# A mixture-of-experts kernel on one core: the router's 24 small products of a tile, in one run or in four groups

## The chip, the cores and the metric

The kernel runs as one launch on one core of a Trainium2 chip. The core has five engines that run side by side, each with its own queue of instructions, and that meet through semaphores: TensorE (PE, matrix products; its weight loads are shown apart as PEld), VectorE (DVE), ScalarE (ACT), GpSimd (POOL) and SyncE (SP, which here issues DMAs). The metric is the time of an execution on the device, in microseconds (us); lower is better. The kernel before takes 1327.91 us, the median of three runs.

## The reference

```python
# 1. attention-like recurrence over 768 positions, 4 batches x 8 heads x 48 columns  -> x [3072, 384]
# 2. dense feed-forward (moe_*):
a = x @ w_a; b = x @ w_b                 # 384 -> 1536
x2 = (a * b) @ w_out                     # 1536 -> 384
# 3. routed feed-forward (moe2_*), 8 experts, one per token:
logits = x2 @ w_gate                     # 384 -> 8
expert_idx = np.argmax(logits, axis=1)
gate_w = softmax(logits)[expert_idx]
for e in range(8):
    out[mask_e] = gate_w * (relu(x2[mask_e] @ w1[e]) @ w2[e])
```

All arrays are float32. The change touches only how `logits` is placed among the work of step 2.

## The kernel before

Three stages follow each other: the recurrence (`attention`), then in `experts` the dense feed-forward and the routed one. The middle stage is the place of the change.

**Tiles and steps.** The 3072 tokens are six tiles T = 0 to 5 of 512 tokens. The 1536 hidden columns are twelve blocks f = 0 to 11 of 128. One step n = 12 T + f computes one block of one tile: `products(n)` on TensorE makes a and b (18 matmuls of 128x128 by 128x512, L1524; each float32 value is split in a high and a low part, so that three fast products stand for one exact one), ACT copies a out of its PSUM bank (`asb`, L1243), DVE multiplies it with b (`pr`, L1431), ACT takes the high part (`ph`, L1249), POOL the low part (`pl`, L1331), and `project(n)` on TensorE adds the block's part to x2 (9 matmuls, `m_x`, L1538). The queue of TensorE in step n is written out by hand: `products(n)`, then `project(n - 2)`, so that the other engines have two steps for what lies between.

**Router work of the tile before.** While tile T is computed, the results of tile T-1 are routed. All of it sits at fixed steps f of tile T: at f = 1 ACT copies x2 of tile T-1 from PSUM to `xt` (L1221, semaphore `x2_out`); at f = 3 (`L_STEP`) TensorE computes the logits (L1559), and DVE chooses the expert (`choose`, `C_STEP` = 3, L1392 to L1405); at f = 4 ACT takes the exponentials; at f = 5 TensorE computes ranks (L1565, L1566); at f = 6 to 9 it transposes the rows back (3 small matmuls each, L1552), and at f = 8 to 10 it transposes the next tile's x (4 each, L1545).

**The logits.** `logits(T)` is 12 calls of `pe.matmul`: for each k = 0, 1, 2 (128 of the 384 columns) and each i = 0 to 3 (128 of the 512 tokens), with `xt` as the stationary 128x128 operand and `wgs`, 128x8, as the moving one. These are plain float32, and each call becomes two weight loads and two matmuls: the trace shows 24 small products. They stand in one run between `products(n)` and `project(n - 2)` of step f = 3, and the last one raises `lg_done`, for which `choose` waits. The logits of the last tile have no tile behind them and run after the last step.

**Waits.** TensorE's own waits in this stage are for `prod_done` (a bank is free again), `pl_done` (the low part is there), `x2_out` and `xl_done`. Names in the profile: `m_a`, `m_b`, `m_x`, `m_tr` are the PSUM banks `m1_a`, `m1_b`, `m1_x2` and `m1_tr`; `WH`, `WL` are the weights' high and low parts, `xh`, `xl` (or `early`, for even tiles) those of x.

Of the kernel before, what the change touches and what calls it, by code (L numbers as in the profile page):

```python
# [15 lines left out]
P = 128  # L16
# [15 lines left out]
NE, FE = 8, 1024  # L32
KD = DM // P
NF = FF // P
NFE = FE // P
TT = 4
# [11 lines left out]
FIRST_PARTS = 9  # L48
FIRST = [n for n in range(WPC) if (n % 2 == 0 if n < 12 else n < 15)]
WORDER = FIRST + [n for n in range(WPC) if n not in FIRST]  # L50
L_STEP = C_STEP = 3
EXP_STEP = 4
K_STEP = P_STEP = 5
ROW_STEPS = (6, 7, 8, 9)
# [980 lines left out]
def experts(nc, sems, arena, places, early, earlier, wg, w1, w2, tri, ident, consts, x_d, xs_d, out):  # L1035
    meta_d = nc.dram_tensor("meta_scratch", [NE * NTOK, 2], F32).ap()
    ctx = ExitStack()
    with ctx:
# [16 lines left out]
        wgs = sbt(ctx, "wgs", [P, KD, NE])  # L1055
        xt = sbt(ctx, "xt", [P, KD, TW])
# [40 lines left out]
        s = {n: sem("e_" + n) for n in names}  # L1097
# [7 lines left out]
        TILES = NT // TT  # L1105
        STEPS = TILES * NF
# [4 lines left out]
        def logits_of(T):  # L1111

            return ap_[1][:, 0:TT * NE] if T == TILES - 1 else trp[:, DM:DM + TT * NE]
# [396 lines left out]
        def _(pe):  # L1510
# [5 lines left out]
            def products(n):  # L1516
                T, f = divmod(n, NF)
                if n > 1:
                    pe.wait_ge(s["prod_done"], n - 1)
                for dst, w in ((ap_[n % 2], wa_), (bp_[n % 2], wb_)):  # L1520
                    i = 0
                    for k in range(KD):
                        for A, B in ((WH, xh), (WH, xl), (WL, xh)):
                            last = pe.matmul(dst[:, 0:TW], w(A, k, f), B[T % 2][:, k, :], start=(i == 0), stop=(i == 8))  # L1524
                            i += 1
                last.then_inc(s["ab_filled"], 1)

            def project(n):
                T, f = divmod(n, NF)
                if n < STEPS - 1:  # L1530
                    pe.wait_ge(s["pl_done"], n + 1)
                else:
                    pe.wait_ge(s["last_low"], 1)
                for d in range(KD):
                    if T and f == 0:
                        pe.wait_ge(s["x2_out"], (T - 1) * KD + d + 1)
                    for i, (A, B) in enumerate(((ph, WH), (pl, WH), (ph, WL))):
                        last = pe.matmul(x2p[d][:, 0:TW], wo_(B, f, d), A[:, n % 3, :], start=(f == 0 and i == 0), stop=(f == NF - 1 and i == 2))  # L1538
                    if f == NF - 1 and d < KD - 1:
                        last.then_inc(s["x2_filled"], 1)  # L1540
                last.then_inc(s["mm3_done"], 1)

            def transpose_x(T, k, bank):
                for t in range(TT):
                    last = pe.transpose(bank[:, t * P:(t + 1) * P], xin[T % 2][:, t, k * P:(k + 1) * P], idn[:, :])  # L1545
                last.then_inc(s["tr_filled"], 1)

            def transpose_rows(T, i):

                bank = RB[i] if T == TILES - 1 else trp  # L1550
                for k in range(KD):
                    last = pe.transpose(bank[:, k * P:(k + 1) * P], xt[:, k, i * P:(i + 1) * P], idn[:, :])  # L1552
                last.then_inc(s["rt_filled"], 1)

            def logits(T):
                for k in range(KD):
                    pe.wait_ge(s["x2_out"], T * KD + k + 1)
                    for i in range(TT):
                        last = pe.matmul(logits_of(T)[:, i * NE:(i + 1) * NE], xt[:, k, i * P:(i + 1) * P], wgs[:, k, :], start=(k == 0 and i == 0), stop=(k == KD - 1 and i == TT - 1))  # L1559
                last.then_inc(s["lg_done"], 1)  # L1560

            def ranks(T):
                pe.wait_ge(s["one_hot"], T + 1)
                R, n = ranks_of(T), TT * NE
                last = pe.matmul(R[:, 0:n], tris[:, 0, :], O[:, :, :].rearrange("p i e -> p (i e)"), start=True, stop=False)  # L1565
                last = pe.matmul(R[:, 0:n], tris[:, 1, :], AA[:, T % 2, 0:TT, :].rearrange("p i e -> p (i e)"), start=False, stop=True)  # L1566
                last.then_inc(s["rank_done"], 1)
                if T == TILES - 1:
                    pe.matmul(x2p[2][:, 0:NE], tris[:, 1, :], AA[:, (T + 1) % 2, 0, :], start=True, stop=True).then_inc(s["total_done"], 1)
            for n in range(STEPS + 2):  # L1570
                T, f = divmod(n, NF)
                if n < STEPS:
                    if f == 0:
                        pe.wait_ge(s["xl_done"], T * KD + KD)
                    if T == 0 and f % (NF // 2) == 0:

                        pe.wait_ge(s["w_low"], 2 * KD if f == 0 else len(FIRST) + 2 * KD)
                    products(n)
                    if n == X_STEPS[0]:
                        pe.wait_ge(s["m_const"], 64)  # L1580
                    if T and f == L_STEP:
                        logits(T - 1)
                    if T and f == K_STEP:
                        ranks(T - 1)
                    if T and f in ROW_STEPS:
                        i = ROW_STEPS.index(f)
                        if i == 0:
                            pe.wait_ge(s["rank_out"], T)
                        elif i < TT - 1:
                            pe.wait_ge(s["rt_out"], (T - 1) * TT + i)  # L1590
                        elif T < TILES - 1:
                            pe.wait_ge(s["xl_done"], (T + 1) * KD + 1)
                        else:
                            pe.wait_ge(s["rt_out"], (T - 1) * TT + i)
                        transpose_rows(T - 1, i)
                if T == 0 and (f == 2 or f == NF // 2 + 2):

                    pe.wait_ge(s["w_low"], len(FIRST) if f == 2 else WPC)
                if n >= 2:
                    project(n - 2)  # L1600
                if T < TILES - 1 and f in X_STEPS:
                    k = X_STEPS.index(f)
                    if k == 0:
                        pe.wait_ge(s[f"xin_in{(T + 1) % 2}"], 16 * ((T + 1) // 2) + 16)
                    if k and (k > 1 or not T):
                        pe.wait_ge(s["xl_done"], (T + 1) * KD + k)
                    if T and k < 2:
                        pe.wait_ge(s["rt_out"], (T - 1) * TT + 3 + k)
                    transpose_x(T + 1, k, trp)


            pe.wait_ge(s["prod_done"], STEPS)
            logits(TILES - 1)
            for i in range(TT):
                transpose_rows(TILES - 1, i)
            ranks(TILES - 1)
# [101 lines left out]
```

## Time and profile before

| what | value |
|---|---|
| runs | 1326.36, 1327.91, 1329.21 us; median 1327.91 |
| profiled execution, its own time | 1328.2 us |
| its span (first to last instruction) | 1326.3 us |
| granted TensorE clock, mean over the span | 0.988 |
| TensorE busy | 1258.2 us, 95% of the span |
| dense feed-forward (the stage of the change) | about 535 to 1016 us |

The granted clock is a share of 2.4 GHz; 0.50 is the lower level, 1.2 GHz. A stretch that shows a share between them had a part at either level. Busy matmuls are pipelined: a large one shows 0.40 us, but the next begins 0.23 us after it, and that distance is what it costs.

### The profile page before, as it was taken

The page shows a single profiled execution, that of the slowest core. Times are in us where ns is not written, and L with a number is a line of the kernel's source. Part 1 is how long each engine was busy: PE and PEld are TensorE (multiplying, and loading weights), DVE is VectorE, ACT ScalarE, POOL GpSimd, SP SyncE. Part 2 cuts the span into 40 slices and gives each one's busy share as a digit, 9 for nine tenths or more (in the row PEclk, how much of TensorE's full clock was granted, in tenths as well). Part 3 has the DMA queues.
Part 4 walks back from the last instruction along what each step waited for, and adds up shares of the span by engine and source line. Part 5 has one row for each costly group of instructions (what it writes and reads, how often), then busy time and mean ns, then how long its engine had stood idle before and what let it go on. Part 6 is the DMA issues. An engine that isn't in the chain of part 4 may idle for free.

```text
span 1326.3 us, 29322 instructions
## 1 busy us (share of the span) xinstructions
PE 1258.2 (95%) x12322; PEld 1099.8 (83%) x12322; DVE 708.9 (53%) x1032; ACT 658.0 (50%) x1236; POOL 177.4 (13%) x163
## 2 busy tenths in 40 slices
PE   6899999999999998999999999999999899999996
PEld 5888888888888887888888888888888799999996
DVE  6899999999999987411112111111123434444442
ACT  8888888788888856122222222212222434444442
POOL 1000000000000000121231422314134111111111
PEclk9999999999999999999999999999999999999998
DMA  7125566655555435300020010000002233434343
GB/s 137 38 56 151 160 175 196 183 153 150 161 163 156 126 100 199 134 0 24 1 48 1 14 35 1 24 1 18 7 1 84 75 120 132 140 138 135 135 140 116
DMA packets 198691, 126.87 MB, mean 96 GB/s; under 512 B 159388, under 2 KB 178627, under 8 KB 198576
## 3 DMA queue, kind: packets, MB, share of 16 engines
q1 hardware_dynamic: 192656, 115.43, 29.7%
q0 software_dynamic: 4352, 9.47, 2.0%
q8 instruction: 89, 1.46, 0.4%
q10 hardware_dynamic: 1568, 0.30, 0.1%
q14 instruction: 26, 0.21, 0.1%
HBM read 73.04 MB, written 53.70 MB: 96 GB/s over the span
## 4 chain that ended last, share of the span: by engine, by line
PE 56%; DMA 1%; issue 1%; POOL 1%; SPq 0%; DVE 0%; POOLq 0%; ACT 0%; ACTq 0%
PE m_x L1538 12%; PE m_a L1524 11%; PE m_b L1524 11%; PE e_y L1662 10%; PE e_h L1650 9%; PE m_tr L1559 1%; PE e_tr L1620 1%; DMA meta_scratch<-meta,pos 1%; DMA xe<-xs_scratch 1%; PE m_tr L1545 0%; PE m_tr L1552 0%; PE m_a L1559 0%; DMA xs_scratch<-x2s,pos 0%; POOL xs_scratch L1319 0%; POOL meta_scratch L1324 0%
## 5 line engine op out<-in xcount | busy, mean ns | idle before, releaser
L1431 DVE TENSOR_TENSOR pr<-asb,m_b 128x512 f32<-128x512 f32 x72 | 49.5, 687 | 351.6 <-ACT asb L1243 351.6
L1243 ACT COPY asb<-m_a 128x512 f32<-128x512 f32 x72 | 42.2, 586 | 355.4 <-PE m_b L1524 355.4
L884 PE MATMUL score<-QK 96*64 96x32 f32 x5376 | 181.0, 223 | 12.0 <-DVE QK L663 5.3
L884 PEld LDWEIGHTS score<-QK 96*64 96x64 f32 x5376 | 169.1, 138 | 26.3 <-DVE QK L663 10.0
L663 DVE TENSOR_TENSOR QK<-QK,E 96x1536 f32<-96x1536 f32 x80 | 140.5, 1756 | 4.1 <-PE score L884 4.1
L1331 POOL TENSOR_TENSOR pl<-pr,ph 128x512 fp32r<-128x512 f32 x71 | 91.4, 1288 | 340.2 <-ACT ph L1249 340.2
L1494 DVE SCALAR_TENSOR_TENSOR hl<-e_h,hh 128x512 fp32r<-128x512 f32 x64 | 44.2, 691 | 148.1 <-ACT hh L1286 148.1
L1650 PE MATMUL e_h<-xeh,early 128*128 128x512 f32 x384 | 119.9, 390 | 0.2 <-DVE xel L1485 0.2
L842 PE MATMUL turn<-msk,arena 128*96 128x128 f32 x576 | 85.4, 283 | 22.8 <-ACT QK L386 10.7
L842 PEld LDWEIGHTS turn<-msk,arena 128*96 128x96 f32 x576 | 56.3, 126 | 41.2 <-ACT QK L386 17.4
L1538 PE MATMUL m_x<-ph,WH 128*128 128x512 f32 x216 | 89.9, 416 | 0.6 <-POOL pl L1331 0.6
L1538 PE MATMUL m_x<-ph,WL 128*128 128x512 f32 x216 | 87.7, 406 | 0.0
L1538 PE MATMUL m_x<-pl,WH 128*128 128x512 f32 x216 | 87.2, 404 | 0.0
L1662 PE MATMUL e_y<-w2h,hh 128*128 128x384 f32 x256 | 87.1, 340 | 0.0
L1662 PE MATMUL e_y<-w2h,hl 128*128 128x384 f32 x256 | 85.8, 335 | 0.0
L1662 PE MATMUL e_y<-w2l,hh 128*128 128x384 f32 x256 | 85.7, 335 | 0.0
L1650 PEld LDWEIGHTS e_h<-xeh,early 128*128 128x128 f32 x384 | 72.1, 188 | 15.2 <-issue 0.4
L1650 PE MATMUL e_h<-xel,early 128*128 128x512 f32 x192 | 74.9, 390 | 0.0
L1286 ACT ACTIVATE hh<-e_h 128x512 fp32r<-128x512 f32 x64 | 38.3, 598 | 69.9 <-PE e_h L1650 69.9
L1524 PE MATMUL m_a<-early,WH 128*128 128x512 f32 x216 | 69.0, 401 | 2.6 <-PEq L120 2.6
L1312 POOL MEMSET x2s<- 128x192 f32 x1 | 0.3, 267 | 522.1 <-POOLq L120 522.1
L1524 PE MATMUL m_b<-early,WH 128*128 128x512 f32 x216 | 67.0, 392 | 0.0
(247 smaller groups left out, 2877.3 us busy)
## 6 DMA issues: line engine op xcount, KB each, us to landing
xs_scratch<-zeros SPq DMA_DIRECT2D x12, 3072.0 KB, 11.3
raw<-w SPq DMA_DIRECT2D x19, 1536.0 KB, 6.7
xe<-xs_scratch SPq DMA_DIRECT2D x8, 768.0 KB, 6.4
arena<-a_re SPq DMA_DIRECT2D x32, 144.0 KB, 2.9
arena<-k SPq DMA_DIRECT2D x32, 144.0 KB, 2.8
arena<-q SPq DMA_DIRECT2D x32, 144.0 KB, 3.0
vB<-v SPq DMA_DIRECT2D x64, 72.0 KB, 2.7
x_scratch<-y_sb SPq DMA_DIRECT2D x32, 144.0 KB, 2.9
```

Source lines behind the costliest of these rows:

```text
L663: tt(right_left, right_left, e, ALU.mult).then_inc(s["updated"], 1)
L842: last = pe.transpose(turn[0:R2, n % 2, j * P:(j + 1) * P], x, msk[:, 0:P])
L884: last = pe.matmul(score[n % 2][CH * g:CH * g + CH, a * HALF:(a + 1) * HALF], KT[i][0:R2, h, c * CH:(c + 1) * CH], x, start=True, stop=True)
L1243: act.copy(asb[:, n % 2, :], ap_[n % 2][:, 0:TW]).then_inc(s["a_out"], 1)
L1286: act.activation(hh[:, f, :], hp[f % 2][:, 0:ET], ACT.Relu).then_inc(s["hh_done"], 1)
L1331: pool.tensor_tensor(pl[:, n % 3, :], pr[:, n % 2, :], ph[:, n % 3, :].bitcast(F32), ALU.subtract).then_inc(s["pl_done"], 1)
L1431: dve.tensor_tensor(pr[:, n % 2, :], asb[:, n % 2, :], bp_[n % 2][:, 0:TW], ALU.mult).then_inc(s["prod_done"], 1)
L1494: dve.scalar_tensor_tensor(out=hl[:, f, :], in0=hp[f % 2][:, 0:ET], scalar=0.0, in1=hh[:, f, :].bitcast(F32), op0=ALU.max, op1=ALU.subtrac ...
L1524: last = pe.matmul(dst[:, 0:TW], w(A, k, f), B[T % 2][:, k, :], start=(i == 0), stop=(i == 8))
L1538: last = pe.matmul(x2p[d][:, 0:TW], wo_(B, f, d), A[:, n % 3, :], start=(f == 0 and i == 0), stop=(f == NF - 1 and i == 2))
L1650: last = pe.matmul(hp[f % 2][:, 0:ET], A[:, k, f * P:(f + 1) * P], B[:, k, :], start=(i == 0), stop=(i == 8))
L1662: last = pe.matmul(yp[t][:, 0:DM], A[:, f, t * P:(t + 1) * P], B[:, f, :], start=(f == 0 and i == 0), stop=(f == NFE - 1 and i == 2))
```

## The change

The twelve calls are dealt out by token block. `logits(T, i)` now computes the three calls (six small products) of one block i over all k. Four groups stand at four places of the queue of TensorE: at f = 2 and f = 3, one between `products(n)` and `project(n - 2)` and one behind `project(n - 2)`. The group with i = 3 raises `lg_done`. Each group waits for all three copies of `x2_out`. The logits of the last tile keep their form, under the name `last_logits`. No other engine's code is changed.

```diff
-L_STEP = C_STEP = 3
+L_STEPS = (2, 3)
+C_STEP = 3
...
-            def logits(T):
+            def logits(T, i):
+
+                pe.wait_ge(s["x2_out"], T * KD + KD)
+                for k in range(KD):
+                    last = pe.matmul(logits_of(T)[:, i * NE:(i + 1) * NE], xt[:, k, i * P:(i + 1) * P], wgs[:, k, :], start=(k == 0), stop=(k == KD - 1))
+                if i == TT - 1:
+                    last.then_inc(s["lg_done"], 1)
+
+            def last_logits():
+
+                T = TILES - 1
...
-                    if T and f == L_STEP:
-                        logits(T - 1)
+                    if T and f in L_STEPS:
+                        logits(T - 1, 2 * L_STEPS.index(f))
...
+                if T and f in L_STEPS and n < STEPS:
+                    logits(T - 1, 2 * L_STEPS.index(f) + 1)
...
-            logits(TILES - 1)
+            last_logits()
```

On TensorE, in step f = 3 of tile 1, the kernel before has the last product of `products`, all twelve calls of the logits (`m_tr<-wgs,xt`), and then `project`:

```order
L1524 MATMUL m_b<-xl,WH 128x512
L1524 MATMUL m_b<-xh,WL 128x512
L1559 MATMUL m_tr<-wgs,xt 128x8 x12
L1538 MATMUL m_x_0<-ph,WH 128x512
L1538 MATMUL m_x_0<-pl,WH 128x512
L1538 MATMUL m_x_0<-ph,WL 128x512
```

The run of twelve is gone from there; what stands in its place is three. On TensorE, the changed kernel around `project` (`m_x_0` to `m_x_2`) in step f = 3 of the same tile, with a group on both sides:

```order
L1560 MATMUL m_tr<-wgs,xt 128x8 x3
L1539 MATMUL m_x_0<-ph,WH 128x512
L1539 MATMUL m_x_0<-pl,WH 128x512
L1539 MATMUL m_x_0<-ph,WL 128x512
L1539 MATMUL m_x_1<-ph,WH 128x512
L1539 MATMUL m_x_1<-pl,WH 128x512
L1539 MATMUL m_x_1<-ph,WL 128x512
L1539 MATMUL m_x_2<-ph,WH 128x512
L1539 MATMUL m_x_2<-pl,WH 128x512
L1539 MATMUL m_x_2<-ph,WL 128x512
L1560 MATMUL m_tr<-wgs,xt 128x8 x3
L1525 MATMUL m_a<-xh,WH 128x512
```

The nine matmuls of `project` now stand between two groups. Step f = 2 has the same picture: the first two groups moved up one step, from behind its `products`. (Lines of the changed kernel are one higher, since it has one more line at the top.)

## Rows read from the trace of the kernel before

**Rows 1.** The page: busy time by engine; the chain that ended last, by engine.

```profile
PE 1258.2 (95%) x12322; PEld 1099.8 (83%) x12322; DVE 708.9 (53%) x1032; ACT 658.0 (50%) x1236; POOL 177.4 (13%) x163
...
PE 56%; DMA 1%; issue 1%; POOL 1%; SPq 0%; DVE 0%; POOLq 0%; ACT 0%; ACTq 0%
```

**Rows 2.** Waits, 535 to 1016 us: who for whom, total us, times, longest.

```profile
ACT asb L1243 <- PE m_b L1524: 355.4, 72, 9.4
DVE pr L1431 <- ACT asb L1243: 351.6, 72, 11.9
POOL pl L1331 <- ACT ph L1249: 340.2, 71, 11.0
...
PE m_x L1538 <- POOL pl L1331: 0.6, 1, 0.6
```

**Rows 3.** Steps, `asb` to `asb`: us, busy PE, PEld, DVE, ACT, POOL; PEclk; DMA.

```profile
619.86:626.16 6.30, 6.30 (x31) 5.12 (x29) 0.69 (x1) 1.11 (x3) 1.30 (x1) 1.00 0.00 0
626.16:636.67 10.51, 10.51 (x52) 8.89 (x52) 2.59 (x12) 1.10 (x2) 1.27 (x1) 0.84 0.00 0
702.33:708.53 6.20, 6.20 (x30) 5.12 (x29) 0.69 (x1) 1.10 (x2) 1.29 (x1) 1.00 0.00 0
708.53:718.96 10.43, 10.43 (x52) 8.84 (x52) 2.59 (x12) 1.10 (x3) 1.26 (x1) 0.84 0.00 1
...
790.70:801.22 10.52, 10.52 (x52) 8.84 (x52) 2.59 (x12) 1.10 (x2) 1.27 (x1) 0.84 0.00 0
866.89:873.09 6.20, 6.20 (x31) 5.11 (x29) 0.69 (x1) 1.10 (x3) 1.29 (x1) 1.00 0.00 0
873.09:883.53 10.44, 10.44 (x52) 8.92 (x52) 2.59 (x12) 1.10 (x3) 1.26 (x1) 0.84 0.00 1
948.97:955.27 6.30, 6.30 (x31) 5.12 (x29) 0.69 (x1) 1.10 (x2) 1.30 (x1) 1.00 0.01 3
955.27:964.23 8.96, 8.96 (x52) 7.73 (x52) 2.60 (x12) 1.10 (x3) 1.27 (x1) 1.00 0.00 1
970.50:977.24 6.74, 6.74 (x34) 5.48 (x33) 2.73 (x8) 2.06 (x4) 1.29 (x1) 1.00 0.01 4
977.24:983.84 6.60, 6.60 (x34) 5.36 (x31) 0.69 (x1) 2.43 (x4) 1.29 (x1) 1.00 0.00 0
827.44:834.50 7.06, 7.06 (x38) 5.77 (x35) 1.38 (x2) 2.07 (x5) 2.27 (x2) 1.00 0.07 28
```

**Rows 4.** Timeline of PE, tile 1, step 3: start us, duration, line, out<-in.

```profile
625.90 2.74 PE L1559 MATMUL m_tr<-wgs,xt 128*128 128x8 f32 x24
628.50 0.48 PE L1538 MATMUL m_x<-ph,WH 128*128 128x512 f32 x1
628.82 0.40 PE L1538 MATMUL m_x<-pl,WH 128*128 128x512 f32 x1
629.05 0.40 PE L1538 MATMUL m_x<-ph,WL 128*128 128x512 f32 x1
...
629.94 0.63 PE L1538 MATMUL m_x<-ph,WL 128*128 128x512 f32 x1
630.37 0.63 PE L1538 MATMUL m_x<-ph,WH 128*128 128x512 f32 x1
```

**Rows 5.** Timeline of DVE, tile 1, steps 3 and 4.

```profile
628.68 0.19 DVE L1392 COPY L<-m_tr 128x32 f32<-128x32 f32 x1 [1.15 <-PE m_tr L1559]
...
630.12 0.77 DVE L1405 TENSOR_TENSOR AA<-AA,O 128x8 f32<-128x8 f32 x4
637.36 0.69 DVE L1431 TENSOR_TENSOR pr<-asb,m_b 128x512 f32<-128x512 f32 x1 [6.47 <-ACT asb L1243]
```

**Rows 6.** Timeline of ACT, tile 1: the copies of x2, the next `asb`.

```profile
614.56 1.63 ACT L1221 COPY xt<-m_x 128x512 f32<-128x512 f32 x3
619.86 0.59 ACT L1243 COPY asb<-m_a 128x512 f32<-128x512 f32 x1 [3.67 <-PE m_b L1524]
```

**Rows 7.** Stretches at the start of the routed stage; columns as in rows 3.

```profile
1032.70:1036.17 3.47, 3.47 (x18) 3.47 (x19) 0.66 (x2) 0.96 (x2) 0.23 (x1) 0.57 0.39 115
1036.17:1039.01 2.84, 2.61 (x25) 2.42 (x23) 1.57 (x3) 0.96 (x2) 2.23 (x3) 1.00 0.02 1
```

## The prediction

> **What bounds the kernel now.** I read the page first: TensorE is busy for 95% of the span and the chain that ended last runs over it, with next to nothing on other engines [rows 1]. Then the waits of the stage in which the change lies, 535 to 1016 us. ACT, DVE and POOL wait some 340 to 355 us each for work that comes from TensorE, over 72 steps or about 4.9 us a step; TensorE itself waits once, 0.6 us, at the end [rows 2]. So here only what TensorE's queue costs counts, and time taken off it comes off the kernel.
>
> Third, the stage step by step, from one copy of `asb` to the next. A plain step takes 6.30 us in tiles 1, 3 and 5 and 6.20 in tiles 2 and 4. The step that holds the run of logits should take that and the 24 small products. In tile 5 it takes 8.96 us at a granted clock of 1.00. In the other four it takes 10.43 to 10.52 us at a mean clock of 0.84 [rows 3]. TensorE is busy throughout all of these, so the excess isn't a wait. Fourth, the timeline of TensorE shows what it is: behind the run, three large matmuls still start 0.23 us apart, and then they start 0.43 us apart (629.94, 630.37) [rows 4]. That is the lower level, 1.2 GHz. So TensorE's clock falls behind the run of small products in four of five tiles, and comes back before the step is over, since all four lose nearly the same.
>
> **The change part by part.**
>
> *The 24 small products themselves.* Their price at full clock is 8.96 - 6.30 = 2.66 us, 0.111 each [rows 3]. Their number stays. Could four groups of six cost something else than one of 24? The nearest rows are the smaller groups in the same stage: four products of the ranks cost 6.74 - 6.30 = 0.44 us, 0.110 each; three transposes 6.60 - 6.30 = 0.30, 0.100 each; and a step with three transposes on one side of `project` and four on the other costs 7.06 - 6.30 = 0.76, 0.109 each [rows 3]. The price follows the count and not the number of groups. Bounds: at 0.100 each the groups would save 24 x 0.011 = 0.26 us a tile, 1.3 us over five tiles. At the other end, the first large matmul behind the run is followed 0.32 us later by the next, not 0.23 [rows 4]; if that 0.09 came once more for each of three more borders, it would cost 3 x 0.09 x 5 = 1.35 us. I take 0, since the rows on groups of three to seven are nearest in size and speak for a price by count.
>
> *The clock.* What the fall costs is the step's length less that of the same step without it. Tile 1: 10.51 - 8.96 = 1.55. Tile 3: 10.52 - 8.96 = 1.56. Tile 2: 10.43 - 6.20 - 2.66 = 1.57. Tile 4: 10.44 - 6.20 - 2.66 = 1.58. Together 6.26 us [rows 3]. Do groups of six still bring the clock down? The trace has no group of six, so bounds. Above: 24 in a row, 2.66 us without a large matmul between, lower it in four cases of five; the fifth got by, so even such a run doesn't do it every time. Below: in the step from 827.44 us three and four small ones stand on the two sides of `project`, 0.76 us of 7.06, and the clock is 1.00 [rows 3]; steps of that kind are in tiles 1 to 4, twice each. After the change a step holds 12 small ones in two groups, 1.33 us of 7.63, with nine large matmuls (2.1 us) between and eighteen (4.2 us) behind. The longest stretch of small products is 0.67 us, a quarter of what now trips it. The lower bound, no fall in any tile, saves 6.26 us; the upper, a fall at every step that holds two groups, is the rival below. Twelve in a step, spread over two places, is nearer to seven in a step than to 24 in a row, so I take no fall.
>
> Here two rules of the Trainium skill bear on the case. In "TensorE: Matmul & The Clock Gate", section "HAM oscillation — how this bites in real kernels", it ties the lower clock to gaps in which TensorE idles between bursts. Here the engine shows no gap at all around the four falls, so the trace does not agree with that as the only cause; taken alone it would make the change worth nothing, which is the third rival. The section "What's actually happening" of the same page says that the monitor runs freely, so that the same kernel meets it at another phase in each run. That four falls come and a fifth doesn't fits it.
>
> *Moved waits.* Each group now waits for all three `x2_out`. At step 2 they have long come: ACT's three copies of x2 end at 614.56 + 1.63 = 616.2 us, and the products of step 2 end at about 619.8, where `asb` starts [rows 6]. 3.6 us are spare; cost 0. What is queued behind that wait is `project` of step 2, whose first matmuls wait for the same semaphore anyway. On SP and POOL nothing moves.
>
> *`choose` starts later in its step.* `lg_done` now comes behind `project` and the last group. `choose` takes 628.68 to 630.89, 2.2 us [rows 5]. Ahead of DVE's next multiply TensorE still has the eighteen matmuls of step 4, 18 x 0.233 = 4.2 us, and ACT's copy, 0.6 us. So 4.8 - 2.2 = 2.6 us are spare, and behind that stands DVE's idle time. If that cover were gone, `pr` would be late, then `ph` and `pl`, which have another step's slack. Cost 0.
>
> *Sum.* 1328.2 (the profiled execution's own time) - 6.26 + 0 = 1321.9 us. The median of the runs is 0.3 us below that execution, so by it 1327.91 - 6.26 = 1321.65. I say **1321.7 us**. The three runs lie 1.55 and 1.30 us apart, about one fall each: three to five falls in a run fit them, which supports the median as a run with four.
>
> **What else can move the end.** After the dense stage the clock falls once more, where TensorE has waited for the gathered rows: 18 small products take 3.47 us at 0.57, while 25 take 2.61 us at 1.00 directly after [rows 7]. At full speed the 18 would take 18 x 2.61 / 25 = 1.9 us, so this fall costs about 1.6. The change shifts that place by 6 us against the monitor, and it may come out better or worse by about that. The likeliest case's own range is therefore 1321.7 less 1.6, and plus 1.6: 1320.1 to 1323.3.
>
> **The rivals.**
>
> *Falls stay, in both steps (slower).* The mechanism is the density of small products over a whole step, at steps 2 and 3 of tiles 1 to 5. If each of these ten steps lets the clock fall once, the price is 10 x 1.56 = 15.6 us in place of 6.26: 1327.9 + 9.3 = 1337.3 us. It decides from the fifth fall in the run on. For it: twelve small ones in a step are more than any step now bears at full clock. Against it: seven in two places never did it, and a run of 24 escaped once.
>
> *Half of the falls stay.* The groups trip the clock only when the phase is bad, or the runs of before had fewer falls than the profiled one. Two falls saved in place of four: 1327.9 - 3.1 = 1324.8 us. For it: the phase differs by run. Against: the three runs lie within 2.9 us, where runs with none and with four would lie 6 apart.
>
> *The falls have nothing to do with the run (no change).* Then they stay where they are in number: 1327.9 us. For it: one tile has the run and no fall. Against: four falls in 481 us, all directly behind the 24 products.
>
> *Borders cost.* The groups cost their upper bound and the clock stays up: 1321.7 + 1.35 = 1323.0 us, inside the forecast's own range.
>
> **How the numbers follow.** Forecast with borders free or not: 0.76. Half of the falls: 0.11. No change: 0.06. Falls in both steps: 0.05. The remaining 0.02 I leave on the fast side, below the forecast, if the transition gains as well. A change of under 0.2%, 2.7 us, cannot be told from none here. The first two cases and the last are faster by more than that, but half of the falls only just (3.1 us), so I move 0.02 of it to "same": faster 0.87, same 0.08, slower 0.05. The range for 8 in 10 starts at 1320.0 and must take in the half case to leave out no more than two: 1320.0 to 1325.0.
>
> **What would show it.** In the changed profile each of the ten steps with groups should take 6.30 + 1.33 = 7.63 us (7.53 in even tiles) at clock 1.00, and no large matmul of the stage should start 0.43 us after the one before. TensorE's wait in the stage should stay at about 0.6 us in all, and the multiply of step 4 should still wait for `asb`. The forecast is wrong if stretches of steps 2 and 3 show a clock under 1.00, or if the groups of six cost more than 0.67 us each, or if TensorE waits for `x2_out`. It is wrong as to the reason if the time falls by 6 us with the clock as before.

## The result, and the profile after

| | before | changed |
|---|---|---|
| median of six runs each | 1328.56 us (1326.36 to 1332.38) | 1323.77 us (1322.31 to 1324.34) |
| profiled execution, its own time | 1328.2 us | 1323.86 us |
| its span | 1326.3 us | 1321.9 us |

The ratio of the changed kernel to the one before is 0.9961, with a 95% interval of 0.9949 to 0.9973: 5.2 us faster, 3.6 to 6.8 by the interval. 1321.7 us was predicted, range 1320.0 to 1325.0.

On the page, TensorE is busy for 4.2 us less than in [rows 1], with the same instructions:

```profile
PE 1254.0 (95%) x12322; PEld 1097.0 (83%) x12322; DVE 709.1 (54%) x1032; ACT 659.2 (50%) x1236; POOL 178.3 (13%) x163
```

Now the steps that hold the groups, from one `asb` to the next, columns as in [rows 3]; two for each tile, those of tiles 1, 2 and 5:

```profile
614.42:620.72 6.30, 6.30 (x31) 5.12 (x29) 0.69 (x1) 2.64 (x6) 1.29 (x1) 1.00 0.01 3
620.72:628.32 7.60, 7.60 (x42) 6.42 (x41) 0.69 (x1) 1.10 (x2) 1.29 (x1) 1.00 0.00 0
628.32:635.95 7.63, 7.63 (x40) 6.37 (x40) 2.60 (x12) 1.11 (x2) 1.29 (x1) 1.00 0.00 0
701.64:709.21 7.57, 7.57 (x41) 6.41 (x41) 0.69 (x1) 1.11 (x2) 1.29 (x1) 1.00 0.00 0
709.21:716.79 7.58, 7.58 (x40) 6.38 (x40) 2.60 (x12) 1.11 (x3) 1.29 (x1) 1.00 0.00 1
...
943.74:951.35 7.61, 7.61 (x42) 6.43 (x41) 0.69 (x1) 1.11 (x3) 1.30 (x1) 1.00 0.01 2
951.35:958.98 7.63, 7.63 (x40) 6.37 (x40) 2.60 (x12) 1.11 (x2) 1.29 (x1) 1.00 0.00 1
```

The granted clock is 1.00 in all ten such steps, and none lasts over 7.64 us. The steps of 10.4 to 10.5 us at 0.84 [rows 3] are gone. The timeline of TensorE around the two groups of tile 1's step 3 shows the large products behind each group 0.23 us apart, where they stood 0.43 apart in [rows 4]:

```profile
628.07 0.73 PE L1560 MATMUL m_tr<-wgs,xt 128*128 128x8 f32 x6
628.65 0.48 PE L1539 MATMUL m_x<-ph,WH 128*128 128x512 f32 x1
628.97 0.40 PE L1539 MATMUL m_x<-pl,WH 128*128 128x512 f32 x1
629.20 0.40 PE L1539 MATMUL m_x<-ph,WL 128*128 128x512 f32 x1
...
630.83 0.73 PE L1560 MATMUL m_tr<-wgs,xt 128*128 128x8 f32 x6
631.41 0.48 PE L1525 MATMUL m_a<-xh,WH 128*128 128x512 f32 x1
631.73 0.40 PE L1525 MATMUL m_a<-xl,WH 128*128 128x512 f32 x1
```

The two profiled executions, cut at the same places (starts of the first and the last `asb` and of the first `e_h` product), tell where the time went:

| piece | before | changed | difference |
|---|---|---|---|
| start to first `asb` | 535.63 | 536.50 | +0.87 |
| first to last `asb` (the stage of the change) | 474.29 | 468.20 | -6.09 |
| last `asb` to first `e_h` (the passage to the routed stage) | 29.09 | 30.40 | +1.31 |
| first `e_h` to the end | 287.29 | 286.80 | -0.49 |
| span | 1326.3 | 1321.9 | -4.4 |

The stage gave 6.09 us. Some of it was lost where nothing was changed. In the passage, the stretches of the changed kernel that answer to [rows 7] are these:

```profile
1027.51:1033.26 5.75, 5.75 (x27) 5.75 (x28) 1.58 (x3) 1.44 (x3) 1.94 (x2) 0.51 0.24 68
1033.26:1035.10 1.84, 1.61 (x15) 1.42 (x14) 0.65 (x2) 0.48 (x1) 1.41 (x2) 1.00 0.03 1
```

27 small products ran at 1.2 GHz in place of 18. At the start of the stage it is the same: the stretch from the first large product takes longer at a lower clock, first before, then changed:

```profile
529.64:533.05 3.41, 3.41 (x10) 2.73 (x11) 0.00 (x0) 0.00 (x0) 0.28 (x2) 0.63 0.59 128
```

```profile
529.73:533.91 4.18, 4.18 (x10) 3.31 (x11) 0.00 (x0) 0.00 (x0) 0.28 (x2) 0.50 0.77 164
```

That stretch lies ahead of all that was changed, so the 0.77 us in it is chance between two executions, not the change. The 1.31 us of the passage are most likely chance too. Over the profiles of kernels with the same code there (the experiments below included) the passage takes 28.96 to 29.09 us in four, 29.78 in one and 30.31 to 30.80 in six, and kernels without a fall in the stage are on both sides: 28.97 us with two runs of twelve in two steps, 30.34 with four groups of six.

### The profile page after: what moved, and what is told of

It is laid out like the page before. It is cut to its first block, busy times and chain, and to the rows that moved or that the text cites. A ratio compares the mean times of both kernels' runs of the same rounds, so it can differ in the third digit from the quotient of the medians.

```text
span 1321.9 us, 29322 instructions
## 1 busy us (share of the span) xinstructions
PE 1254.0 (95%) x12322; PEld 1097.0 (83%) x12322; DVE 709.1 (54%) x1032; ACT 659.2 (50%) x1236; POOL 178.3 (13%) x163
## 4 chain that ended last, share of the span: by engine, by line
PE 58%; issue 1%; POOL 0%; DMA 0%; DVE 0%; ACT 0%; POOLq 0%; ACTq 0%
PE m_a L1525 12%; PE m_x L1539 11%; PE m_b L1525 11%; PE e_y L1675 10%; PE e_h L1663 10%; PE m_tr L1560 1%; PE e_tr L1633 1%; PE m_tr L1553 0%; PE m_tr L1546 0%; PE m_x L1638 0%; PE m_a L1570 0%; DMA xs_scratch<-x2s,pos 0%; DMA xe<-xs_scratch 0%; POOL xs_scratch L1320 0%; POOL out L1355 0%
```

## The experiments

Two theories stood at first. **Run theory:** the unbroken run of 24 small products lowers the clock; broken up, it doesn't. **Share theory:** what matters is how much of a few microseconds the small products fill, broken up or not. Beside them, that the order or the wait of the new code did it, and that the fall belongs to the place and not to the products. All kernels below differ from the changed one as shown or told, and in one line more: in the code of SyncE, in the routed stage, the count of extra slots is read with a test of its range, which the changed kernel leaves out there.

```diff
-            over = count_of(sp, more, OV)
+            over = nc.values_load(more, [sp.engine], min_val=0, max_val=OV)
```

This line stands behind the stage that is judged. From the first `e_h` product to the end, ten of the twelve take 286.79 to 286.98 us, against 286.80 in the changed kernel; the other two are the one with 42 spare calls alone, 288.68, and the one with 35, 287.24.

Since executions differ by some microseconds ahead of the stage (the first `asb` came between 533.05 and 540.95 us), kernels with a single run are judged by their steps and by the length of the stage, first to last `asb`: 474.29 us with four falls, 468.20 with none. A fall is a step whose mean granted clock is under 1.00; outside the steps named in this document there is none in the stage in any profile. The whole times of the kernels with a single run were, in the order of the text: 1321.33, 1325.24, 1328.19, 1320.07, 1334.81, 1334.91, 1334.18 and 1326.52 us. The 1328.19 us of the four groups of six, which show no fall, come from the start: its first `asb` comes at 540.95 us.

**One run, in the new order** (eleven runs).

```diff
-                    if T and f in L_STEPS:
-                        logits(T - 1, 2 * L_STEPS.index(f))
+                    if T and f == 3:
+                        for i in range(TT):
+                            logits(T - 1, i)
...
-                if T and f in L_STEPS and n < STEPS:
-                    logits(T - 1, 2 * L_STEPS.index(f) + 1)
```

> The 24 small products go back into one run in step 3, but keep the order and the wait of the changed kernel (block by block). Theory (the run lowers the clock, its order doesn't matter): the step behind the run takes 10.4 to 10.5 us at clock 0.84 in most of the five tiles (three to five of them), 8.96 where not, and the median is the one of before within 2 us. Rival (what helped is the order by block or the one wait): no fall, 8.96 us in each of the five steps, about 1322 to 1324 us.

1329.3 us, ratio 1.0004 (0.9993 to 1.0014) to the kernel before, which took 1328.22 us beside it: all of the gain is gone. The stage takes 474.27 us. Step 3 of its five tiles:

```profile
631.39:641.90 10.51, 10.51 (x52) 8.85 (x52) 2.60 (x12) 1.10 (x2) 1.26 (x1) 0.84 0.00 0
713.74:724.19 10.45, 10.45 (x52) 8.88 (x52) 2.60 (x12) 1.10 (x3) 1.26 (x1) 0.84 0.00 1
795.93:806.45 10.52, 10.52 (x52) 8.86 (x52) 2.60 (x12) 1.11 (x3) 1.26 (x1) 0.84 0.00 0
878.30:888.74 10.44, 10.44 (x52) 8.96 (x52) 2.60 (x12) 1.10 (x2) 1.26 (x1) 0.84 0.00 1
960.49:969.45 8.96, 8.96 (x52) 7.73 (x52) 2.60 (x12) 1.10 (x3) 1.26 (x1) 1.00 0.00 1
```

The same four falls. The new order and the new wait are in this kernel and give nothing; the gain comes from where the products stand.

**Two runs of twelve, in steps 2 and 3, ahead of `project`.** Both groups of a step are called at the first place, and the second place is empty.

> Two runs of twelve small products, 1.33 us each, ahead of project in steps 2 and 3. Theory (only a long unbroken run does it): no fall, 7.63 us for each of the ten steps, the time of the changed kernel within 1.5 us. Rival (a group of six is about the limit): falls in some of the ten steps, 9.2 us and a clock under 0.9 there.

No fall, stage 467.94 us, steps of 7.56 to 7.61. Twelve in a row are as good as six.

**Two runs of twelve in step 3, on both sides of `project`.**

> All 24 in step 3 again, twelve ahead of project and twelve behind it, with its nine large matmuls (2.1 us) between. Theory that the length of the run decides: no fall, the step takes 8.96 us. Rival that the sum within a step decides: falls as in before, about 10.5 us in most of the five steps.

No fall, stage 468.00 us, step 3 at 8.89 to 8.95. All 24 are back in one step, with nine large products in their middle; the sum over a step doesn't decide.

**Four groups of six in step 3, three large products after each of the first three.**

> Four groups of six in step 3, with three large matmuls of project (0.7 us) after each of the first three: 24 small products within 4.8 us, the longest run 0.67 us. If the length of the unbroken run decides: no fall, the step takes 8.96 us. If the share of small products over a few microseconds decides, it lies between before and the changed kernel: falls in none to three of the five tiles, 1.56 us each.

No fall, stage 468.16 us:

```profile
631.48:640.44 8.96, 8.96 (x52) 7.70 (x52) 2.60 (x12) 1.10 (x2) 1.28 (x1) 1.00 0.00 0
...
792.96:801.93 8.97, 8.97 (x52) 7.71 (x52) 2.60 (x12) 1.10 (x3) 1.28 (x1) 1.00 0.00 0
```

**18 ahead of `project`, six behind it.**

> In step 3, a run of 18 small products (2.0 us) ahead of project and six behind it. Twelve in a row never lowered the clock in ten steps, 24 in a row did in 13 of 19 places. If the bound lies near 24, no fall and 8.96 us for each of the five steps; if it lies below 18, one to three falls, 10.5 us.

No fall, stage 468.06 us. So far both theories hold.

**One large product in the middle of the run.** Twelve small ones, the first product of `project`, twelve small ones, the rest of `project`: this separates them, since it halves the unbroken run and hardly changes the share.

```diff
+                    if T and f == 3:
+                        logits(T - 1, 0)
+                        logits(T - 1, 1)
...
                         last = pe.matmul(x2p[d][:, 0:TW], wo_(B, f, d), A[:, n % 3, :], ...)
+                        if T and f == 1 and d == 0 and i == 0:
+                            logits(T - 1, 2)
+                            logits(T - 1, 3)
```

(The step of `project` is two behind, so its f = 1 is step 3.)

> Twelve small products, one large one of project (0.23 us), twelve small ones, the other eight of project. Theory that the unbroken run decides: no fall, as with two runs of twelve, stage 468.0 to 468.2 us. Rival that the share of small products over a few microseconds decides: it is nearly that of the run of 24, so two to four falls of 1.56 us, stage 471 to 474.5 us.

Four falls, in tiles 1, 2, 3 and 5; stage 474.29 us. The run theory falls. Step 3 of tiles 4 and 5:

```profile
878.39:887.26 8.87, 8.87 (x52) 7.70 (x52) 2.59 (x12) 1.10 (x2) 1.26 (x1) 1.00 0.00 1
959.01:969.52 10.51, 10.51 (x52) 8.83 (x52) 2.59 (x12) 1.10 (x2) 1.26 (x1) 0.84 0.00 1
```

The timeline of TensorE in tile 1, the runs of twelve and the large products behind them:

```profile
631.22 1.40 PE L1563 MATMUL m_tr<-wgs,xt 128*128 128x8 f32 x12
632.48 0.48 PE L1539 MATMUL m_x<-ph,WH 128*128 128x512 f32 x1
632.79 1.40 PE L1563 MATMUL m_tr<-wgs,xt 128*128 128x8 f32 x12
634.05 0.48 PE L1539 MATMUL m_x<-pl,WH 128*128 128x512 f32 x1
...
635.00 0.63 PE L1539 MATMUL m_x<-pl,WH 128*128 128x512 f32 x1
635.42 0.63 PE L1539 MATMUL m_x<-ph,WL 128*128 128x512 f32 x1
635.85 0.63 PE L1539 MATMUL m_x<-ph,WH 128*128 128x512 f32 x1
```

No run here is longer than the runs of twelve that did nothing elsewhere, and still the large products come to stand 0.43 us apart. What this kernel shares with the one before is that 24 small products lie close together, within 2.83 us here (631.22 to 634.05). With three large products after each of the first three groups of six they lie within 4.8 us (4 x 0.67 + 9 x 0.23), and the clock holds in all five tiles. Of the two theories the share theory is the one that fits all of these kernels.

**An added run in step 11, narrow and wide.** The changed kernel, and 24 more small products in tiles 1 to 4, whose result nobody reads; once with the 8 columns of `wgs` as the moving operand, once with the 128 of the identity.

```diff
+                    if 0 < T < TILES - 1 and f == 11:
+                        pe.wait_ge(s["xl_done"], (T + 1) * KD + KD)
+                        for j in range(12):
+                            pe.matmul(trp[:, 0:8], xt[:, j % KD, (j // KD) * P:(j // KD + 1) * P], wgs[:, 0, :], start=True, stop=True)
```

(Wide: `trp[:, 0:128]` and `idn[:, :]`.)

> The changed kernel with a run of 24 extra small products (8 columns wide, result unused) in step 11 of tiles 1 to 4, between products and project. If an unbroken run of that length lowers the clock wherever it stands: step 11 takes 8.9 us more at the lower clock, in two to four tiles (6.2 + 2.66 + 1.56 = 10.4), 8.9 where not. If the fall belonged to the place (step 3, its DVE and ACT work), the added run costs 2.66 us a tile and no fall: 1323.8 + 10.6 = 1334.4 us.

> As the run of 24 narrow products in step 11, but each 128 columns wide (the identity moves in place of the 8 router columns). The spare products of 128 columns before the routed stage took 0.117 us each, so the run should last 2.7 to 2.8 us, as long as the narrow one. If what counts is the time without a 512-wide product, the clock falls as with the narrow run; if it counts what moves through the array, 16 times more columns hold it up: no fall, step 11 at 8.9 to 9.0 us in all four tiles.

The step with the added run, first narrow, then wide, tiles 1 to 4:

```profile
681.03:689.94 8.91, 8.91 (x52) 7.70 (x52) 0.69 (x1) 1.10 (x2) 1.26 (x1) 1.00 0.37 87
764.04:774.54 10.50, 10.50 (x52) 8.84 (x52) 0.69 (x1) 1.10 (x2) 1.26 (x1) 0.84 0.23 85
849.38:859.84 10.46, 10.46 (x52) 8.85 (x52) 0.69 (x1) 1.10 (x2) 1.26 (x1) 0.84 0.01 2
933.94:942.90 8.96, 8.96 (x52) 7.73 (x52) 0.69 (x1) 1.10 (x3) 1.26 (x1) 1.00 0.01 2
```

```profile
682.96:691.83 8.87, 8.87 (x53) 7.71 (x52) 0.69 (x1) 1.10 (x2) 1.27 (x1) 1.00 0.39 89
765.93:774.89 8.96, 8.96 (x53) 7.73 (x52) 0.69 (x1) 1.11 (x3) 1.26 (x1) 1.00 0.26 98
849.68:858.55 8.87, 8.87 (x53) 7.71 (x52) 0.69 (x1) 1.10 (x2) 1.27 (x1) 1.00 0.01 2
932.65:941.61 8.96, 8.96 (x53) 7.73 (x52) 0.69 (x1) 1.11 (x3) 1.26 (x1) 1.00 0.01 2
```

The narrow run lowers the clock at a place where DVE and ACT do no router work, in two of four tiles: a fall doesn't need step 3. (The expectation's "8.9 us more" is a slip; its bracket has the sum, 10.4 us for a step with a fall.) The narrow kernel's whole time, 1334.91 us, lies near the 1334.4 of the rival by chance: the stage is 13.64 us longer than the changed kernel's, four runs and two falls, while the start and the passage came out 2.6 us shorter. The wide run lasts as long and lowers it in none. None of four is not much, since a narrow run can be spared too: if each wide run had the even chance that the narrow one had at this place, all four would be spared in one case of 16. Against it stand 17 of 24 places in tiles 1 to 5 where 24 narrow products this close lowered the clock: 4 of 5 before, 4 of 5 in one run by block, 4 of 5 with one large between, 3 of 5 in the next experiment, 2 of 4 here. So the wide run is likely to be the safer one, with one execution to show it. What moves differs in more than width: the identity, mostly zeros, in place of router weights. No run tells the two apart.

The count of 24 places leaves out one kind. The last tile's own 24 narrow products, in one run behind the last step, stand in all fourteen profiles, and the clock falls right behind them in three only (here in the kernel with the narrow run, and in those with 42 spare calls below). What follows them there is twelve transposes of 128 columns. Why the same run is spared so much more often there stays open; the share of falls is no property of the run alone.

**The run 1.4 us later.** One run by block in step 3 as in the first experiment, and six more large products once, in step 1 of tile 1.

```diff
+                    if n == NF + 1:
+                        for _ in range(6):
+                            pe.matmul(trp[:, 0:TW], wa_(WH, 0, 0), xh[1][:, 0, :], start=True, stop=True)
```

> One run of 24 in step 3 of tiles 1 to 5, with six extra large products (6 x 0.233 = 1.4 us) once, in step 1 of tile 1, so that all later work comes 1.4 us later. Twice the clock fell in tiles 1 to 4 and not in 5. If the point of time within the chip's own rhythm decides, the pattern of tiles with a fall changes, to fewer than four; if something in tile 5 spares it, tiles 1 to 4 fall again and the stage takes 474.3 + 1.4 = 475.7 us.

Three falls, in tiles 2, 3 and 5. Step 3, tiles 1 to 5:

```profile
624.97:633.92 8.95, 8.95 (x52) 7.72 (x52) 2.60 (x12) 1.10 (x2) 1.26 (x1) 1.00 0.00 0
705.79:716.22 10.43, 10.43 (x52) 8.84 (x52) 2.60 (x12) 1.10 (x2) 1.26 (x1) 0.84 0.00 1
787.97:798.51 10.54, 10.54 (x52) 8.90 (x52) 2.59 (x12) 1.10 (x3) 1.26 (x1) 0.84 0.00 0
870.40:879.29 8.89, 8.89 (x52) 7.70 (x52) 2.59 (x12) 1.10 (x2) 1.26 (x1) 1.00 0.00 1
951.04:961.55 10.51, 10.51 (x52) 8.85 (x52) 2.60 (x12) 1.11 (x3) 1.26 (x1) 0.84 0.00 1
```

Nothing in tile 5 spares it, and tile 1 is spared here, as tile 4 was with one large product between. Which tiles are hit isn't fixed by the tile; that the point of time decides fits, but isn't shown. The Trainium skill ("TensorE: Matmul & The Clock Gate", section "What's actually happening") says that the monitor behind the clock is free-running and doesn't start anew with the kernel, and the changing pattern agrees with that. How far each execution's own phase and how far the 1.4 us moved the pattern, one execution can't tell apart.

**Towards a better version: the passage.** TensorE waits there 4.4 us for the gathered rows, and the first transposes then run at 1.2 GHz. Changed kernel with more unused products in that wait (five runs):

```diff
-            spare(25)
+            spare(42)
```

> The changed kernel with 42 in place of 25 calls of unused products (two of 0.116 us each) while TensorE waits for the gathered rows before the routed stage. The wait there was 4.4 us, 17 more calls fill 4.0 us of it. If the idle time lowers the clock there, the first rows are transposed at full clock: the stretch from the first of these transposes to the first e_h product shrinks from 7.6 us to some 5.5, 1 to 2 us off the changed kernel (1321.8 to 1322.8). If the clock falls for another reason or the rows come later than before: no gain, 1323.8 us.

1321.58 us, ratio 0.9941 (0.9928 to 0.9955). The stretch from the first of these transposes to the first `e_h`, 7.6 us in the changed kernel, is now

```profile
1026.18:1031.02 4.84, 4.61 (x43) 4.42 (x41) 2.23 (x4) 1.92 (x4) 1.25 (x2) 1.00 0.26 79
```

at full clock, as expected and shorter. But the passage as a whole, last `asb` to first `e_h`, went from 30.40 to only 29.37 us: the transposes began 24.5 us after the last `asb`, not 22.8. Here the clock fell earlier, behind the last tile's own 24 products, and the 84 spare ones took 11.48 us. So the 2.2 us in the medians are not shown to be the passage's: between the two profiles the start gave 3.05 us, the passage 1.03, and the last piece took 1.88 back.

**More spare products ahead of the dense stage too** (six runs): with the 42, 13 in place of 6 calls of `spare_early` where TensorE waits 1.8 us for DVE's scan at the end of the recurrence.

> The kernel with 42 spare calls before the routed stage, and besides 13 in place of 6 spare calls (two small products each) where TensorE waits 1.8 us for DVE's scan at the end of the recurrence. If that wait is what lowers the clock before the dense stage, it stays up and the first asb comes at 533.4 us or earlier in every profile: 1320 to 1321.5 us. If the narrow products behind it or the 2.6 us gap between the two programs lower it anyway: no gain, 1321.6 us, or up to 0.5 us more.

1319.54 us, all six runs within 1319.26 to 1320.02, ratio 0.9929 (0.9910 to 0.9948). It beats both kernels: its slowest run lies below the fastest of the changed one, 1322.31 us, with the kernel before at 1328.56 us beside the one and 1328.75 beside the other. The intervals of this one and of the last overlap, and that the seven calls made the difference isn't shown. The profile has the clock at 1.00 ahead of the stage, with the first `asb` at 533.15 us, but so had the last kernel's without the seven calls, 533.45 us. The next kernel, which has the 13 as well, shows it lowered there from 531 us on, with the first `asb` at 537.36: not "in every profile".

**35 spare calls** in place of 42, the 13 kept (six runs).

> As the kernel with spares at both ends, with 35 calls in place of 42 before the routed stage. There the 84 products ran without a pause into the transposes, so these may have waited for them and not for the rows. 14 products fewer take 1.6 us off at full clock. If the rows are there by then: first transpose 23.0 us after the last asb in place of 24.7, 1318.0 to 1318.6 us. If they come only when the transposes start now, TensorE waits up to 1.6 us and nothing is gained: 1319.5 us; if the clock falls again in that wait, 1320 to 1321.5 us.

1320.94 us (1319.81 to 1324.39), ratio 0.9932 (0.9908 to 0.9957): no difference from 42 that can be measured. In its profile the transposes come 22.8 us after the last `asb`, behind a wait of 2.1 us for the rows in which the clock holds, and the passage takes 27.80 us, as hoped. In this execution the clock did not fall behind the last tile's 24 products, so one profile can't tell how much of the gain over 29.54 us is due to the 35. In the median it doesn't show; executions differ more than that elsewhere.

## Why the prediction was right, and where it wasn't

**The clock term: right.** 6.26 us for four falls, none left. Measured in the stage: 6.09, where 0.11 of the difference is the products' (below), and the one-run kernel gives it back (474.27 us against 474.29). The rival of falls in both steps and that of half the falls are out: none of the five arrangements that spread the 24 out (groups of six in two steps, twelves in two steps, twelves in one, sixes in one, 18 and six) shows a fall in steps 2 and 3.

**The products: right in sum, by two things that cancel.** Steps 2 and 3 together cost 2.63 to 2.75 us over two plain ones, 13.41 us over five tiles against 5 x 2.66 = 13.30 for the run. But the borders are not free. In the timeline of the changed kernel above, the 0.32 us between the first two large products come behind both groups (628.65 to 628.97, and 631.41 to 631.73). What makes up for it is that six small products last 0.58 us up to the next large one, 0.097 each, where 24 last 2.60, 0.108 each [rows 4]: 4 x (0.58 + 0.09) = 2.68 us a tile against 2.60 + 0.09 = 2.69. Both bounds of the prediction came true at once; its 0 was right with a share of luck, and "the price follows the count" was not the whole reason. Its own limit of 0.67 us a group was passed by a hair in tiles 2 and 4, where two groups cost 7.58 - 6.20 = 1.38 us.

**The bound between three and 24: right in result, its reasoning wrong.** I argued from "the longest stretch of small products is 0.67 us, a quarter of what now trips it". One large product in the middle halved that stretch and saved nothing. What the nine large products between the groups do, as far as these runs show, is thin the small ones out, not interrupt them.

**Moved waits and `choose`: right.** TensorE's one wait in the stage is the same, and DVE's multiply of step 4 still waits for `asb`, less long than in [rows 5]. The waits from 535 to 1011 us, and the multiply in the timeline of DVE:

```profile
DVE L L1393 <- PE m_tr L1560: 9.5, 5, 1.9
...
PE m_x L1539 <- POOL pl L1332: 0.6, 1, 0.6
```

```profile
636.65 0.69 DVE L1432 TENSOR_TENSOR pr<-asb,m_b 128x512 f32<-128x512 f32 x1 [2.83 <-ACT asb L1244]
```

2.83 us are spare where 2.6 were worked out.

**What was mis-sized** is the step from stage to kernel: 1321.7 was forecast, 1323.77 measured. Between the profiles, 1321.9 was forecast and 1323.86 measured: the passage came out 1.31 us worse, inside the 1.6 allowed either way, the start 0.87 worse, the stage 0.17 short of its 6.26, and the last piece 0.49 better. The sum set the passage at 0, and no term stood for the start at all. As to the medians, that of the kernel before was 1328.56 us beside the changed one, 0.65 above the base that the sum began with. That the forecast still held is a matter of its range, not of these terms.

I read the 1.55 and 1.30 us between three runs as single falls in this stage. The fourteen profiles speak against that: the first `asb`, ahead of the stage, starts anywhere from 533.05 to 540.95 us, and the first 100 us tell much of it. Where their mean clock is 1.00 (eight profiles) it starts at 533.05 to 536.50; at 0.98 (two) at 534.32 and 538.16; at 0.97 (four) at 537.36 to 540.95. The one-run kernel and the one with one large product between are among the last four, and their stages took 474.27 and 474.29 us, as before's did. The spread of the runs comes at least in part from there, so it was no evidence for four falls in the median run. The difference of the medians is 4.8 us, that of the ratio 5.2, and the 6.2 forecast lies within its interval.

**The rule on idle gaps** (the Trainium skill, "TensorE: Matmul & The Clock Gate", section "HAM oscillation — how this bites in real kernels"): it puts the lower clock down to waits between bursts of matmuls, and its remedy is a loop that does more of the matmuls before it waits. The runs do not bear that out as the only cause, since TensorE was busy for the whole 10.5 us of each step with a fall. Where it does wait, in the passage, the transposes ran at full speed in all three kernels that filled it wholly or but for 2.1 us. Behind waits of 4.3 to 4.7 us (ten profiles) they began at the lower clock; behind 2.4 us (the kernel with the narrow run) they began at full speed, and the clock fell a microsecond later.

## What to carry to other kernels

Look at the granted clock in the steps around dense runs of narrow products, not only at waits: an engine that is 100% busy can still pay for them a second time in the large products behind. If their order is free, thin them out among large products, several large ones after each few. Here three large ones after every six small were enough, and nine after twelve or 18; one large one in the middle of 24 was not. And read a gain stage by stage, since a few microseconds are lost or won at places that nobody touched.

## What the runs showed of the hardware that was not expected

- 24 products of 8 columns within 2.6 to 2.9 us lowered the clock in 17 of 24 places in tiles 1 to 5, with TensorE busy throughout, and in 3 of 14 profiles behind the last step; the same number over the same time with 128 columns in none of four. Each fall cost 1.5 to 1.6 us in the 512-column products behind it.
- The price of a float32 product of 128 rows and 8 columns is that of one of 128 columns here: the added step took 8.91 and 8.96 us narrow and 8.87 and 8.96 us wide, both at full clock.
- Behind each group of narrow products the first large one costs 0.09 us more, and the products of a short group take less: 0.58 us for six, 2.60 us for 24, up to the next large one.
- Executions of one kernel differ by several microseconds for reasons outside the stage. The ranges are 6.0 us for the kernel before, 2.0 for the changed one and 0.8 with 42 spare calls and 13 ahead of the stage, which looks as if fewer falls made them narrower. But the one with 35 spare calls, without a fall in the stage too, has 4.6. The clock in the first 100 us is part of it; what lowers it there stays open.
